# The last dense tiles multiplied and routed token tile by token tile, with two first-layer weight remainders on VectorE

### Which function is being tuned?

```python
# dense stage
h = x @ w_in
g = np.where(h >= 1, h, np.where(h <= -1, 0.0, (h + 1) ** 2 / 4))
x = g @ w_out
# routing and experts
noisy_logits = x @ w_gate + np.log1p(np.exp(x @ w_noise)) * noise
top2 = np.argpartition(-noisy_logits, 2, axis=1)[:, :2]
top2_w = softmax of the two chosen logits
for e in range(8):
    for k in range(2):
        mask = top2[:, k] == e
        h = np.maximum(x[mask] @ w1[e], 0.0)
        out[mask] += top2_w[mask, k, None] * (h @ w2[e])
```

### What does the change do?

The 12 token tiles are routed in four phases instead of three: the last chunk becomes two phases of two tiles, with logits and ranks of the last phase in another PSUM bank. The gates of the last four dense steps (44 to 47) get buffers of their own, in the half of the chunk's input buffers that is no longer used. TensorE computes the first layer of steps 44 to 47 without second-layer work between, then the second layer of steps 42 and 43, and then takes the last four steps token tile by token tile, with transposes and logits between them. VectorE makes both first-layer remainders of expert 0 before the routing of the last chunk; GpSimd's two second-layer remainders wait for the mixing table. GpSimd's scatters of the middle chunk move behind the last gate.

```diff
@@ -51,6 +51,11 @@
     NTAB = NBLK + 2
     W1N, W2N = KC * FE, FC * DM
     SLOT = W1N + W2N
+    FIRST_T = [CH * c for c in range(NCH)] + [NT - CH // 2]
+    TILES = [b - a for a, b in zip(FIRST_T, FIRST_T[1:] + [NT])]
+    NPH = len(TILES)
+    BY_TILE = NCH * NF - 4
+    END = FIRST_T[NPH - 2]
     LATE = 1
     LEAD = 10
     SB_B = S - BANK
...
@@ -177,8 +182,7 @@
         oh = mem("r_onehot", [P, 2, CH, NE], F32)
         slot_of = mem("r_slot", C_, F32)
 
-        x2T_end = nc.alloc_sbuf_tensor_at("x2_T_end", [P, CH, KC, P], F32,
-                                          offset=first + T_AT + 3 * KC * BANK * 4)
+        x2T_end = nc.alloc_sbuf_tensor_at("x2_T_end", [P, CH, KC, P], F32, offset=first + T_AT)
 
         mem, _ = region(T_AT, T_AT + 2 * KC * BANK * 4)
         xin = mem("x_rows", [P, DM], F32)
...
@@ -362,10 +366,25 @@
         HALF0 = HEADS // 2
         AT_RANK = BANK // 4
         WARM = 60
-        logits = ps_o[:, 0:CH * 2 * NE].rearrange("p (t e) -> p t e", t=CH)
-        END_T = (ps_p, ps_b, ps_a, ps_p)
+        END_T = (ps_p, ps_a, ps_p, ps_a)
 
         block = ctx.enter_context(nc.Block())
+
+        def phase_of(t):
+            return max(c for c in range(NPH) if FIRST_T[c] <= t)
+
+        def gates(op, m):
+
+            if m < BY_TILE:
+                return op[:, m % 2, :]
+            return (xTh if op is gTh else xTl)[:, 1, m - BY_TILE, :]
+
+        def route_at(c):
+
+            return ps_b if c == NPH - 1 else ps_o
+
+        def logits_of(c):
+            return route_at(c)[:, 0:TILES[c] * 2 * NE].rearrange("p (t e) -> p t e", t=TILES[c])
 
         def due(g, ahead, *early):
 
...
@@ -661,14 +680,12 @@
             pool.wait_ge(s_xt_made, HEADS)
             with pool.Fori(HALF0, NF + F_XT) as m:
                 glue(m)
-            for ch in range(1, NCH):
-                for f in range(F_XT, NF):
-                    glue(NF * ch + f)
-                    if f < F_XT + CH:
-                        scatter(CH * (ch - 1) + f - F_XT)
-                if ch + 1 < NCH:
-                    with pool.Fori(NF * (ch + 1), NF * (ch + 1) + F_XT) as m:
-                        glue(m)
+            for f in range(F_XT, NF):
+                glue(NF + f)
+                if f < F_XT + CH:
+                    scatter(f - F_XT)
+            with pool.Fori(2 * NF, NCH * NF - 1) as m:
+                glue(m)
 
             def expert_hi(e, x):
                 to = w_hi[:, e % 2, x * QUARTER:(x + 1) * QUARTER].rearrange("p (c f) -> p c f", f=FE if x < 2 else DM)
...
@@ -707,13 +724,14 @@
             pool.wait_ge(s_h_ready, NCH * NF)
             expert_hi(0, 0)
             expert_hi(0, 1)
-            pool.wait_ge(s_end_done, CH)
+            glue(NCH * NF - 1)
+            for t in range(CH, 2 * CH):
+                scatter(t)
             expert_hi(0, 2)
             expert_hi(0, 3)
-            for t in range(CH * (NCH - 1), NT):
+            for t in range(2 * CH, NT):
                 scatter(t)
-            pool.wait_ge(s_first_lo, 1)
-            expert_rest(0, 1).then_inc(s_w1_ready, 1)
+            pool.wait_ge(s_mix_made, 1)
             expert_rest(0, 2)
             expert_rest(0, 3).then_inc(s_w2_ready, 1)
             for e in range(1, NE):
...
@@ -866,13 +886,14 @@
                     if F_XT <= f < F_XT + KC and ch + 1 < NCH:
                         x_hi(ch + 1, f - F_XT)
             end_copy(0)
+            r_copy(END)
+            r_copy(END + 1)
             end_copy(2)
-
-
-            for t in range(CH * (NCH - 1), NT):
-                r_copy(t)
-            softplus(NCH - 1)
-            act.wait_ge(s_diff_made, NCH)
+            softplus(NPH - 2)
+            r_copy(END + 2)
+            r_copy(END + 3)
+            softplus(NPH - 1)
+            act.wait_ge(s_diff_made, NPH)
             act.activation(e2[:], diff[:], ACT.Exp).then_inc(s_e2_made, 1)
 
 
...
@@ -1088,24 +1109,30 @@
                             positions(ch - 1)
                     if F_XT <= f < F_XT + KC and ch + 1 < NCH:
                         x_lo(ch + 1, f - F_XT)
-            for j in (1, 3):
+            def end_copy(j):
                 dve.wait_ge(s_end_done, j + 1)
-                dve.tensor_copy(X2[:, CH * (NCH - 1) + j, :], ps_s[:, j * BANK:(j + 1) * BANK]).then_inc(s_end_b, 1)
-
+                dve.tensor_copy(X2[:, END + j, :], ps_s[:, j * BANK:(j + 1) * BANK]).then_inc(s_end_b, 1)
 
             def first_rest(at, n):
                 return dve.tensor_tensor(w_lo[:, 0, at:at + n], w_raw[:, 0, at:at + n],
                                          w_hi[:, 0, at:at + n].bitcast(F32), ALU.subtract)
 
-            dve.wait_ge(raw_in[0][0], 16)
-            dve.wait_ge(hi_in[0][0], 16)
-            first_rest(0, QUARTER).then_inc(s_first_lo, 1)
-            choose(NCH - 1)
-            one_hots(NCH - 1)
-            positions(NCH - 1)
+            end_copy(1)
+            for x in range(2):
+                dve.wait_ge(raw_in[0][x], 16)
+                dve.wait_ge(hi_in[0][x], 16)
+                last = first_rest(x * QUARTER, QUARTER)
+            last.then_inc(s_w1_ready, 1)
+            choose(NPH - 2)
+            one_hots(NPH - 2)
+            end_copy(3)
+            positions(NPH - 2)
+            choose(NPH - 1)
+            one_hots(NPH - 1)
+            positions(NPH - 1)
             dve.memset(sums[:], 0.0)
             dve.wait_ge(s_counted, 1)
-            link(dve.tensor_copy(cnt[:], ps_b[:, 0:NE]))
+            link(dve.tensor_copy(cnt[:], ps_a[:, 0:NE]))
             link(dve.scalar_tensor_tensor(out=rstart[:], in0=iota_e[:, 0, :], scalar=float(CAP), in1=cnt[:],
                                           op0=ALU.mult, op1=ALU.add))
             link(dve.tensor_scalar(cnt_up[:], cnt[:], float(P - 1), None, ALU.add))
...
@@ -1162,7 +1189,8 @@
                 dve.tensor_tensor(g_pick[:, k_, 0, :], g_[:, 0, :], first_low[:, k_, :], ALU.mult)
                 last = dve.tensor_tensor(g_pick[:, k_, 1, :], g_[:, 1, :], first_low[:, 1 - k_, :], ALU.mult)
             link(last)
-            link(dve.tensor_tensor(g_order[:], g_pick[:, :, 0, :], g_pick[:, :, 1, :], ALU.add))
+            dve.tensor_tensor(g_order[:], g_pick[:, :, 0, :], g_pick[:, :, 1, :], ALU.add).then_inc(s_mix_made, 1)
+            dve.wait_ge(s_mix_made, 1)
 
 
             def b_xlo(b):
...
@@ -1317,6 +1345,23 @@
                     ins = pe.matmul(h[:, :], win_l[:, kc, fs], xTh[:, ch % 2, kc, :], start=False, stop=(kc == KC - 1))
                 ins.then_inc(s_h_ready, 1)
 
+            pe_last = [None]
+
+            def layer2_tile(m, x):
+                f = m % NF
+                y = ps_s[:, x * BANK:(x + 1) * BANK]
+                hi, lo = gates(gTh, m)[:, x * P:(x + 1) * P], gates(gTl, m)[:, x * P:(x + 1) * P]
+                pe.matmul(y, hi, wout_h[:, f, :], start=(f == 0), stop=False)
+                pe.matmul(y, hi, wout_l[:, f, :], start=False, stop=False)
+                pe_last[0] = pe.matmul(y, lo, wout_h[:, f, :], start=False, stop=(f == NF - 1))
+
+            def layer2_end(x, tiles):
+                for m in tiles:
+                    pe.wait_ge(s_gt_lo, m + 1)
+                    layer2_tile(m, x)
+                if m == NCH * NF - 1:
+                    pe_last[0].then_inc(s_end_done, 1)
+
             def layer2(m):
                 ch, f = m // NF, m % NF
                 if f == 0 and ch > 0:
...
@@ -1325,44 +1370,38 @@
                     pe.wait_ge(s_wout_split, f // (NF // HALF0) + 1)
                 pe.wait_ge(s_gt_lo, m + 1)
                 for x in range(CH):
-                    y = ps_s[:, x * BANK:(x + 1) * BANK]
-                    xs = slice(x * P, (x + 1) * P)
-                    pe.matmul(y, gTh[:, m % 2, xs], wout_h[:, f, :], start=(f == 0), stop=False)
-                    pe.matmul(y, gTh[:, m % 2, xs], wout_l[:, f, :], start=False, stop=False)
-                    ins = pe.matmul(y, gTl[:, m % 2, xs], wout_h[:, f, :], start=False, stop=(f == NF - 1))
-                    if m == NCH * NF - 1:
-                        ins.then_inc(s_end_done, 1)
-                if m < NCH * NF - 1:
-                    ins.then_inc(s_l2_done, 1)
+                    layer2_tile(m, x)
+                pe_last[0].then_inc(s_l2_done, 1)
 
             def r_T(t):
-                c, x = t // CH, t % CH
-                if c < NCH - 1:
-                    pe.wait_ge(s_y_copied, CH * (c + 1))
+                if t < END:
+                    pe.wait_ge(s_y_copied, CH * (t // CH + 1))
                     ps = ps_p
                     if t == 0:
                         pe.wait_ge(s_of_made, HEADS)
                 else:
+                    x = t - END
                     ps = END_T[x]
                     pe.wait_ge((s_end_a, s_end_b)[x % 2], x // 2 + 1)
                     if x == 1:
                         pe.wait_ge(s_clamped, NCH * NF)
-                    elif x == 3:
-                        pe.wait_ge(s_rt_copied, t - 2)
```

(106 more changed lines are left out.)

### Where does the old version spend its time?

How to read it: one execution, slowest core, us unless ns; L and a number is a source line. 1 busy time by engine, 2 the same in 40 slices (tenths; PEclk the granted TensorE clock), 3 DMA queues, 4 the chain that set the end, 5 groups by cost and what they waited for, 6 DMA issues and landing times.

```text
span 959.3 us, 12924 instructions
## 1 busy us (share of the span) xinstructions
PE 900.4 (94%) x4192; PEld 713.2 (74%) x4193; DVE 361.8 (38%) x618; ACT 338.5 (35%) x511; POOL 365.9 (38%) x265
## 2 busy tenths in 40 slices
PE   8999999999999999999999966999999999999960
PEld 6667676767668888878887855888888888888850
DVE  5666777786602233233323251222222222222234
ACT  3455555565444344334433320222222222222210
POOL 2013323210127622125222537800530755765555
PEclk9899999999999999999999978999999999999995
DMA  4235445431118999994000297711834879796658
GB/s 100 72 94 141 129 126 130 104 71 36 41 54 260 267 291 291 291 289 136 22 1 1 78 340 254 272 44 44 309 129 140 286 275 359 248 341 227 205 159 275
DMA packets 161710, 166.17 MB, mean 173 GB/s; under 512 B 47908, under 2 KB 117124, under 8 KB 161672
## 3 DMA queue, kind: packets, MB, share of 16 engines
q1 hardware_dynamic: 132856, 96.27, 33.6%
q0 software_dynamic: 19968, 54.53, 17.9%
q10 hardware_dynamic: 8848, 14.88, 4.5%
HBM read 110.45 MB, written 51.95 MB: 169 GB/s over the span
## 4 chain that ended last, share of the span: by engine, by line
PE 87%; DMA 4%; POOL 3%; DVE 2%; issue 2%; ACT 1%; POOLq 0%; ACTq 0%; DVEq 0%
PE ps_po L1466 15%; PE ps_scores L1442 15%; PE ps_po L1266 12%; PE ps_scores L1254 7%; PE ps_ab L1316 4%; PE ps_ab L1315 4%; PE ps_ab L1317 4%; PE ps_scores L1330 4%; PE ps_scores L1332 4%; PE ps_scores L1331 4%; PE ps_scores L1238 4%; PE ps_scores L1451 3%; PE ps_ab L1221 2%; DMA w_raw<-in_moe_w_dram 2%; PE ps_po L1429 1%
## 5 line engine op out<-in xcount | busy, mean ns | idle before, releaser
L586 POOL TENSOR_TENSOR w_lo<-w_raw,w_hi 128x2048 fp32r<-128x2048 f32 (+1 forms) x47 | 180.2, 3836 | 150.0 <-DMA w_hi<-in_moe_w_dram 49.7
L1266 PE MATMUL ps_po<-probs,v_sums 128*128 128x258 f32 (+1 forms) x384 | 141.2, 491 | 1.6 <-ACT o_sums L790 1.6
L641 POOL TENSOR_TENSOR h_gate<-h_quad,h_over 128x512 f32<-128x512 f32 x48 | 61.7, 1286 | 157.1 <-ACT h_quad L819 156.7
L960 DVE TENSOR_REDUCE row_max<-ps_scores 128x1 f32<-128x768 f32 x96 | 91.6, 956 | 66.7 <-PE ps_scores L1238 66.2
L1266 PEld LDWEIGHTS ps_po<-probs,v_sums 128*128 128x128 f32 x384 | 67.3, 191 | 60.2 <-issue 55.0
L1175 DVE TENSOR_SCALAR h_relu<-ps_scores 128x512 f32<-128x512 f32 x27 | 18.7, 692 | 243.3 <-PE ps_scores L1442 243.3
L778 ACT ACTIVATE probs<-ps_scores 128x768 f32<-128x768 f32 x96 | 77.7, 810 | 81.5 <-PE ps_scores L1254 81.5
L620 POOL TENSOR_TENSOR X_T<-o_sums,row_rinv 64x512 f32<-64x512 f32 (+1 forms) x32 | 33.3, 1060 | 149.8 <-DMA row_rinv<-rr_dram 149.7
L1466 PE MATMUL ps_po<-w_hi,h_T_hi 128*128 x216 | 87.2, 404 | 0.0
L1020 DVE TENSOR_TENSOR gT_lo<-h_gate,gT_hi 128x512 fp32r<-128x512 f32 x48 | 33.2, 693 | 141.7 <-ACT gT_hi L824 141.7
L1442 PE MATMUL ps_scores<-w_hi,x_T_hi 128*128 x216 | 84.9, 393 | 1.6 <-DVE x_T_lo L1170 1.6
(11 more groups left out here) (172 smaller groups left out, 1503.8 us busy)
## 6 DMA issues: line engine op xcount, KB each, us to landing
w_raw<-in_moe_w_dram SPq DMA_DIRECT2D x32, 1024.0 KB, 7.2
w_hi<-in_moe_w_dram POOLq DMA_DIRECT2D x32, 1024.0 KB, 7.5
rows_dram<-zero_row SPq DMA_DIRECT2D x1, 26624.0 KB, 96.2
done_dram<-zero_row SPq DMA_DIRECT2D x1, 7936.0 KB, 123.4
x_rows<-rows_dram ACTq DMA_DIRECT2D x29, 256.0 KB, 4.5
done_dram<-y_rows ACTq DMA_DIRECT2D x27, 256.0 KB, 2.1
w_hi<-in_moe_w_in_dram POOLq DMA_DIRECT2D x8, 512.0 KB, 4.4
w_raw<-in_moe_w_in_dram SPq DMA_DIRECT2D x8, 512.0 KB, 3.8
```

Source lines behind the costliest of these rows:

```text
L586: return pool.tensor_tensor(w_lo[:, slot, bass.ds(at, n)], w_raw[:, slot, bass.ds(at, n)], w_hi[:, slot, bass.ds(at, n)].bitcast(F32), ALU ...
L960: dve.reduce_max(mx[:, h % 2, t:t + 1], s_bank(s), AX_X).then_inc(s_max_made, 1)
L1266: ins = pe.matmul(ps_po[:, at:end], VS[:, n % 2, c, :], Pf[:, g % 3, at:end], start=(c == 0), stop=(c == QT - 1))
```

### How long did it take before?

| quantity | value |
|---|---|
| median time of three runs | 957.84 us (957.57 to 960.22) |
| profiled execution, its own time | 961.11 us |
| its span in the trace | 959.3 us |
| TensorE busy | 900.4 us (94%) |
| TensorE weight loads | 713.2 us (74%) |
| VectorE / ScalarE / GpSimd busy | 361.8 / 338.5 / 365.9 us |
| mean granted TensorE clock | 0.97 |
| chain that ended last, on TensorE / in transfers | 87% / 4% |

### Faster or slower?

The edit hardly moved the run time (-0.4%).

The changed kernel takes 955.83 us (median of 16 runs, 954.52 to 959.89); the kernel before, timed beside it, 960.13 us (16 runs, 957.48 to 963.04). The ratio is 0.996, 95% interval 0.9951 to 0.9969: 0.4%, about 4 us, faster. The forecast was 952.9 us, and its range of 950.3 to 957.2 holds the time.

A forecast was written before the change was run, and what follows sets the result against it. TensorE was taken to bound nearly the whole span, except the hole between dense stage and experts. About 4 us of earlier start and up to 1.8 us of clock were counted as 5 us, giving 952.9 us, range 950.3 to 957.2.

The forecast's parts named there:

- 4 us of start: Where the dense stage ends and the experts start: the first expert block was to start about 4 us earlier.
- up to 1.8 us of clock: In the first expert block: the clock no longer falls in a gap, giving back up to 1.8 us.
- the price of the split: Last dense steps: four gates in a row hold TensorE up 1.5 to 2 us; last positions come 2.3 us later.
- the issue of the scatters: Behind the last positions: four scatters instead of eight take off 5.1 us, net 2.8 us.
- I take 2 us off their landing: Last scatters before the experts: weight loads start some 8 us earlier, no longer beside them, so landing shortens 2 us.
- the transposes as the next bound: Before the first expert block: with rows some 5 us earlier, the 60 transposes bound the start, ending about 584.6 us.
- The forecast's own way to the slower side: Last chunk's routing: serial gates and two routing rounds delay tables 8 us or more, 961 us; slower by over 0.3%: 0.09.

### Why was the prediction right, and where it wasn't?

**The main cause.** The kernel is 4 us faster (955.83 against 960.13 us, ratio 0.996) because the routing of the last chunk is split, so that four of the eight scatters behind it are issued before the last positions exist. With the split kept and only those four held back until the last positions were made, the kernel took 959.8 us, ratio 0.9998: all of the gain was gone. Part of it comes as the clock: the kernel before, with 104 transposes of the identity instead of 60 in the hole between the dense stage and the experts, held the clock and gained 1.5 us (0.3 to 2.8). The rest, an estimate of some 2.5 us by subtraction with the same uncertainty, would be the earlier start itself. The forecast counted a gain of 5 us (its own terms, 4 us of start and up to 1.8 us of clock, add up to 5.8) from a median of 957.84 us; timed again, the kernel before takes 960.13 us, so the time forecast, 952.9 us, lies further off the measured one than the gain does.

**Right: the price of the split.** The forecast was that four gates in a row would hold TensorE up by 1.5 to 2 us and that the last positions would come 2.3 us later. Between 540 and 563 us TensorE was idle for 1.4 us in the trace after, and not at all before, and counted from ScalarE's first read of step 44, a point that the change leaves in place, the last positions came 2.3 us later (start at 36.71 against 34.39).

**Right: the issue of the scatters.** Four issues less behind the last positions, at 1.3 us each, less those 2.3 us, were to bring the last issue forward by 2.8 us. It came 2.9 us sooner (40.99 against 43.92 us from the same point).

**Wrong: "I take 2 us off their landing".** The forecast was that the weight loads, started some 8 us earlier, would be out of the way of the last scatters. This is the term that was mis-sized. The weight loads did start 7.5 us earlier (543.34 against 550.83), but the scatters of the middle chunk had been moved into the same stretch, and GpSimd issued the last two rounded quarters only behind them, at 563.38 us where the kernel before had them at 559.27. The transfers ran at 417 GB/s between 576 and 580 us, where before they ran at 285, and the last scatter took 7.96 and 7.64 us to land in two traces, against 6.42 before. The rows of the first expert block were to be there some 5 us earlier; from the same point as above they were there 1.5 and 1.7 us earlier. With the middle chunk's scatters put back between the gates the first rows' load was issued 3.7 us after the last scatter instead of 8.9, and 2.1 to 2.5 us sooner from that point, which speaks for the backlog; that kernel lost it again (958.0 us), because the same issues then stood in front of the last gate.

A second cause may be the quarter that the change gives to VectorE. Two of GpSimd's scatter instructions ran into VectorE's two quarter subtractions and took 2.23 and 2.36 us instead of 1.0, which put off all that GpSimd issued behind them. With quarter 1 back on GpSimd one scatter did so, the last rounded quarters were issued 1.2 to 1.4 us sooner from that point, and the last scatter landed in 5.54 us. Executions differ among themselves, and the two kernels' timed medians can't be told apart, so the share of this is open.

**Partly right: the transposes as the next bound, and the clock.** The forecast let the rows land before the 60 transposes ended, at 584.6 us, so that the clock never fell. In both traces of the changed kernel, each the longest of its set of runs, the rows came 1.9 to 2.1 us after the transposes' end, the clock fell to half, and the first products took 8.14 and 7.69 us. With 76 transposes, which leave no gap, they took 5.73 us, but the timed median was the same as with 60 (957.0 us, ratio 0.996 for both). Of the changed kernel's 16 timed runs the seven with the highest granted clock, a mean over the whole span, have a median of 954.98 us. In eight traces, of this kernel and of others that differ only ahead of that point, the time of the execution less the start of the second block's products was 355.3 to 356.3 us. By that, as an estimate, the median of 955.83 us has its second block start near 600 us, where the two traces have it at 604.6 and 602.8. So in many executions the forecast of the clock was probably met, and in the traced ones it wasn't; that would be why the traces show 1.0 and 1.2 us of gain at the second block and the medians 4.

**Missed: what the wait for the mixing tables is for.** The prediction didn't mention it, and it decides the sign. Without that wait GpSimd's two long subtractions begin while VectorE is at the block tables. One table operation of 8 elements per partition then took 9.60 us instead of 0.16, all that needs the tables came later, and the kernel took 965.6 us, ratio 1.0058, slower than the kernel before. With a third subtraction on GpSimd it took 14.04 us, and the kernel 968.9 us. In the kernel before these subtractions began at 579.42 us, behind the scatters and after all the tables (577.22), so nothing had to be guarded; by bringing the scatters forward and the tables back, the change would have made them meet. The forecast's own way to the slower side, tables delayed by 8 us or more, is the size of this delay, but by another mechanism than the serial gates it named.

**Not needed for the gain: the quarter on VectorE.** With quarter 1's remainder on GpSimd and all three behind the mixing tables the kernel took 954.4 us, ratio 0.9948 (0.9928 to 0.9967), which can't be told from the changed kernel.

The Trainium skill, in its page "SBUF — State Buffer", section "Who interferes with whom", states that VectorE and GpSimd share a pair of ports, which a VectorE operation such as tensor_scalar can claim, and that the one which comes second is blocked for the other's whole instruction. The two runs without the wait agree that VectorE blocks outright and doesn't merely slow down; they differ in length, since VectorE was held for two instructions in one (9.60 us) and three in the other (14.04 us), not for one of 4.5 us, and there the measurement decides. Which of the two came first the rows don't settle: VectorE's starts 0.6 us ahead of GpSimd's first subtraction in both.

What stays open: no trace shows the changed kernel itself in one of its quicker executions, so the account of those rests on the timed clocks and on the kernel that differs from it in the place of one quarter, which by itself may shorten the landing.

### What carries over to other kernels?

Where eight serial issues stand behind the last result of a stage, split the stage so that half of them can go earlier; but count what else is put into the same transfers, since in the traces a part of the gain at the issue went again into a longer landing (7.96 us against 6.42). When work moves earlier or later, look for long GpSimd operations that now meet small VectorE ones on the path: a wait that seems idle was worth 10 us here. The same meeting goes the other way round: a VectorE subtraction of 2.28 us held a GpSimd instruction that issues a transfer. And a profile is one execution: here both of the changed kernel were its longest, so compare its time with the median before its spans are read as the gain.

### What did the runs show of the hardware?

- One VectorE tensor_scalar over 128x8 elements, float32 to int32, took 0.16 us by itself and 9.60 and 14.04 us while GpSimd ran two and three subtractions of 128x2048 with both inputs in SBUF; each time it ended within 0.1 us of the last of them. In the changed kernel VectorE's subtraction with one input in PSUM (L1198) ran beside the same GpSimd operations in its usual 0.69 us.
- TensorE idle for 1.9 to 6.2 us in front of the first expert block: the granted clock was 0.50 (1.2 GHz) for the first products and 24 of them took 7.21 to 8.14 us. Idle for 0.1 us or less there: 1.00 (2.4 GHz), and they took 5.72 to 5.74 us.
- An indirect scatter of 128 rows of 2 KB landed 2.71 us after its start where the transfers moved 188 to 262 GB/s around it, and 7.96 and 7.64 us after it where they had over 400 GB/s at its start. In other traces it took 5.5 to 7.8 us.
- A scatter instruction of GpSimd that started inside a VectorE subtraction of 128x2048 with both inputs in SBUF (2.28 us) took 2.2 to 2.5 us instead of 1.0, and ended 0.8 to 0.9 us after that subtraction: two in each trace with two such subtractions there, one in each with one, none where the subtractions ran without scatters beside them.
